# The second MLP in two passes, with the output product from seven block products

**Profiler page.** One profiled execution on the slowest core, in us unless ns is written; L12 is line 12 of the kernel. 1 busy time (PEld: TensorE's weight loads), 2 busy tenths in 40 slices (PEclk: granted clock), 3 DMA queues, 4 the chain that ended last, 5 costly groups with the idle time before them and its releaser, 6 DMA issues.

```text
span 1431.1 us, 23493 instructions
## 1 busy us (share of the span) xinstructions
PE 1400.2 (98%) x8732; PEld 1305.2 (91%) x8732; DVE 955.8 (67%) x1545; ACT 728.0 (51%) x1306; POOL 52.8 (4%) x52
## 2 busy tenths in 40 slices
PE   7899999999999999999999999999999999999999
PEld 5889999999999999999889989898998989899897
DVE  5887767677776779888948374563878557484652
ACT  4665565555656435455636355363655526263450
POOL 5420000000000030000000000000000000000000
PEclk9999999999999999999999999999999999999999
DMA  9332332322231235453311201012241221303112
GB/s 248 84 100 66 93 104 64 92 84 84 67 109 59 70 108 193 177 199 107 144 53 47 78 22 66 37 51 71 92 154 38 96 74 59 116 29 119 51 38 66
DMA packets 124822, 129.11 MB, mean 90 GB/s; under 512 B 52032, under 2 KB 88896, under 8 KB 124736
## 3 DMA queue, kind: packets, MB, share of 16 engines
q1 hardware_dynamic: 121536, 126.77, 27.3%
q10 hardware_dynamic: 3200, 1.18, 0.3%
HBM read 85.46 MB, written 42.47 MB: 89 GB/s over the span
## 4 chain that ended last, share of the span: by engine, by line
PE 60%; DVE 3%; ACT 1%; issue 1%; DVEq 0%
PE pair L776 23%; PE pair L562 10%; PE pair L856 9%; PE pair L855 9%; PE pair L854 9%; DVE block_sb L1795 1%; ACT win_hi L1145 0%; DVE y_lo L1560 0%; DVE win_lo L1529 0%; DVE g_lo L1801 0%; DVE h_sum L1477 0%; ACT u_sb L1226 0%; DVE win_sum L1522 0%; DVE win_sum L1520 0%; DVE win_sum L1524 0%
## 5 line engine op out<-in xcount | busy, mean ns | idle before, releaser
L562 PE MATMUL pair<-x_hi,w_hi 128*128 128x288 f32 x1008 | 304.0, 302 | 12.9 <-DVE h_sb L1440 3.6
L562 PE MATMUL pair<-x_lo,w_hi 128*128 128x288 f32 x1008 | 298.0, 296 | 0.0
L562 PE MATMUL pair<-x_hi,w_lo 128*128 128x288 f32 x1008 | 297.1, 295 | 0.0
L776 PE MATMUL pair<-y_hi,win_hi 128*128 128x384 f32 x672 | 226.5, 337 | 3.7 <-ACT u_sb L1226 1.1
L776 PE MATMUL pair<-y_hi,win_lo 128*128 128x384 f32 x672 | 225.6, 336 | 0.0
L776 PE MATMUL pair<-y_lo,win_hi 128*128 128x384 f32 x672 | 225.4, 335 | 0.0
L856 PE MATMUL pair<-wo_hi,g_lo 128*128 128x512 f32 x576 | 224.9, 391 | 0.0
L855 PE MATMUL pair<-wo_lo,g_hi 128*128 128x512 f32 x576 | 224.7, 390 | 0.0
L854 PE MATMUL pair<-wo_hi,g_hi 128*128 128x512 f32 x576 | 224.1, 389 | 0.1
L562 PEld LDWEIGHTS pair<-x_hi,w_hi 128*128 128x128 f32 x1008 | 189.4, 188 | 20.6 <-issue 5.6
L562 PEld LDWEIGHTS pair<-x_hi,w_lo 128*128 128x128 f32 x1008 | 190.2, 189 | 0.0
(11 more groups left out here) (153 smaller groups left out, 2067.1 us busy)
## 6 DMA issues: line engine op xcount, KB each, us to landing
y_raw<-y_scratch SPq DMA_DIRECT2D x12, 1536.0 KB, 6.8
h_scratch<-h_sb SPq DMA_DIRECT2D x24, 576.0 KB, 3.7
h_raw<-h_scratch SPq DMA_DIRECT2D x6, 2304.0 KB, 8.5
y_scratch<-y_sb SPq DMA_DIRECT2D x12, 768.0 KB, 4.3
part_scratch<-out_sb SPq DMA_DIRECT2D x36, 256.0 KB, 2.0
out_sb<-part_scratch SPq DMA_DIRECT2D x36, 256.0 KB, 2.8
out_dram<-out_sb SPq DMA_DIRECT2D x36, 256.0 KB, 2.3
q_in<-in_q_dram SPq DMA_DIRECT2D x60, 144.0 KB, 2.7
```

Source lines behind the costliest of these rows:

```text
L562: mm = nc.tensor.matmul(bank, w[:, kt, :], m[:, kt, :], start=start and kt == 0 and n == 0, stop=kt == kts - 1 and n == 2, skip_group_chec ...
L776: mm = nc.tensor.matmul(bank, wt[i][:, w, kt, :], mt[:, m, kt, :], start=start and kt == 0 and n == 0, stop=stop and kt == KH - 1 and n == ...
```

**Old kernel.**

- median of three runs: 1436.3 us
- the profiled execution: 1433.37 us, span 1431.1 us
- TensorE busy: 1400.2 us (98%), 8732 matmuls
- VectorE busy: 955.8 us (67%)
- ScalarE busy: 728.0 us (51%)
- granted TensorE clock, mean of the span: 0.996 of full
- HBM read, written: 85.46 MB, 42.47 MB

**Computes.**

```python
def _attn_ref(q, k, v, g_norm):            # q, k, v: 8 x 8 x 576 x 64
    kv = np.einsum('bhsd,bhse->bhde', k, v)
    out = np.einsum('bhsd,bhde->bhse', q, kv)
    rms = np.sqrt(np.mean(out * out, axis=-1, keepdims=True) + 1e-06)
    return (out / rms * g_norm).astype(np.float32)

def _moe_ref(x, w1, w2, w3, w_out):        # 4608 tokens, 512 -> 768 -> 512
    h = np.maximum(np.maximum(x @ w1, x @ w2), x @ w3)
    return (h @ w_out).astype(np.float32)

def _moe2_ref(x, w_in, w_out, s, b):       # 4608 tokens, 512 -> 2048 -> 512
    h = x @ w_in
    r = np.maximum(h, 0.0)
    g = s * (r * r) + b
    return (g @ w_out).astype(np.float32)
```

**Patch.** Pass one forms g for all 2048 hidden units, in 48 steps (six chunks of 768 tokens, eight groups of 256 units, the seven block products as before). The rectification is merged into VectorE's squaring, ScalarE applies s and b, and g goes unsplit, in rows of 768 tokens, to a scratch tensor in HBM. Pass two reads g back for 18 tiles of 256 tokens. For each, VectorE forms four block sums, ScalarE and VectorE split seven blocks of 128 x 1024, and the output product is taken from seven block products of 24 matmuls: g stationary, 256 columns of w_out's blocks moving. The partial output in HBM is gone. y's blocks rotate through twelve places, so that the next chunk's are made before the present chunk ends. The loops of the second MLP are unrolled. Beside this, some steps of the first two stages change their order on ScalarE, VectorE and GpSimd.

```diff
-    HALVES = 2
-    ITS = HALVES * NCH
-    NP = FF2 // (2 * P * HALVES)
-    SLOTS = 2 * NP
-    TT = CT // P
-    ACCS = 3
-    B11, B21, B22, T1, T3, T2, T4 = range(7)
...
+    NP = FF2 // (2 * P)
+    STEPS = NP * NCH
+    YS = 12
+    B11, B21, T2, T1, T4, T3, B22 = range(7)
     Y_OF = {1: B11, 2: B21, 3: B22, 4: T4, 5: T1, 6: T2, 7: T3}
-    BLOCKS = [(1, 1, 0)]
-    for _i in range(1, NP):
-        BLOCKS += [(2, 2, _i - 1), (1, 1, _i), (2, 1, _i - 1), (1, 2, _i - 1)]
-    BLOCKS += [(2, 2, NP - 1), (2, 1, NP - 1), (1, 2, NP - 1)]
-    PLACE = {block: n for n, block in enumerate(BLOCKS)}
-    NB = len(BLOCKS)
+    Y_PLACE = {k: n + 1 for n, k in enumerate((T1, T2, T4, B11, B21, T3, B22))}
+    ROWS1, ROWS2 = 3, 2
+    TILES = TOK // (2 * P)
+    N2 = DM // 2
+    D11, D21, D22, V1, V3, V2, V4 = range(7)
+    D_OF = {1: D11, 2: D21, 3: D22, 4: V4, 5: V1, 6: V2, 7: V3}
+    DEPTH = [6, 7, 0, 1, 2, 3, 4, 5]
+    G_ORDER = [(A11, 0)]
+    for _t in range(-1, TILES - 1):
+        G_ORDER += [(S1, _t + 1), (S2, _t + 1), (A12, _t + 1), (S3, _t + 1)]
+        G_ORDER += [(A11, _t + 2)] if _t + 2 < TILES else []
...
+            def store_row1(n):
+                c, i = divmod(n, NP)
+                sp.wait_ge(row1_done, n + 1)
+                sp.dma_start(g_dram[:, 6 * c:6 * c + 6, i, :],
+                             row1[n % ROWS1].rearrange("p (a n) -> p a n", n=P)).then_inc(row1_stored[n % ROWS1], 16)
+            def store_row2(n):
+                c, i = divmod(n, NP)
+                sp.wait_ge(row2_done, n + 1)
+                sp.dma_start(g_dram[:, 6 * c:6 * c + 6, NP + i, :],
+                             row2[n % ROWS2].rearrange("p (a n) -> p a n", n=P)).then_inc(row2_stored[n % ROWS2], 16)
...
+                if n > 0:
+                    store_row2(n - 1)
+                if c == NCH - 1 and i > 0:
+                    sp.wait_ge(m_done[3], n)
...
+                if t + 2 < TILES:
+                    sp.wait_ge(g_summed, 4 * (t + 1) + 2)
+                    load_raw(S1, t + 2)
+                    sp.wait_ge(g_summed, 4 * (t + 1) + 3)
+                    load_raw(A11, t + 2)
+                    sp.wait_ge(g_ready, G_PLACE[A12, t + 1])
+                    load_raw(A12, t + 2)
+                if t >= 0:
+                    sp.wait_ge(o21_ready, t + 1)
+                    sp.wait_ge(o22_ready, t + 1)
+                    store_out(t, 1)
+                if t + 2 < TILES:
+                    sp.wait_ge(g_ready, G_PLACE[A22, t + 1])
+                    load_raw(A22, t + 2)
+                if t >= 0:
+                    sp.wait_ge(o11_ready, t + 1)
+                    sp.wait_ge(o12_ready, t + 1)
+                    store_out(t, 0)
+            for i in range(2):
+                sp.wait_ge(out_stored[i], 16 * TILES)
...
-            def product(bank, p, i, start, stop):
-                w, m = WEIGHT[p], Y_OF[p]
-                for kt in range(KH):
-                    terms = ((win_hi, y_hi), (win_hi, y_lo), (win_lo, y_hi))
-                    for n, (wt, mt) in enumerate(terms):
-                        mm = nc.tensor.matmul(bank, wt[i][:, w, kt, :], mt[:, m, kt, :],
-                                              start=start and kt == 0 and n == 0,
-                                              stop=stop and kt == KH - 1 and n == 2, skip_group_check=True)
-                return mm
...
+            def product(bank, p, n, start):
...
+                w, k = WEIGHT[p], Y_OF[p]
+                hi, lo, _ = y_block(c, k)
                 if i == 0:
-                    pe.wait_ge(y_ready, 4 * it + 1)
-                if first and i < 2:
-                    pe.wait_ge(y21_ready, NE * (NCH - 1) + i + 1)
-                else:
-                    pe.wait_ge(r_ready, NB * it + PLACE[(2, 1, i - 2)] + 1 if i >= 2 else
...
-            def out_part(it, half, tt, slots, wo2_half=None):
...
-                    pe.wait_ge(g_ready, NB * it + PLACE[(s % 2 + 1, tok, s // 2)] + 1)
-                    if wo2_half is not None and s % 2 == 0:
-                        pe.wait_ge(wo2_ready, NP * wo2_half + s // 2 + 1)
-                    a_hi, a_lo = g_hi[:, s, toks], g_lo[:, s, toks]
-                    nc.tensor.matmul(bank, a_hi, wo2_hi[:, s, :], start=(s == 0), stop=False, skip_group_check=True)
-                    nc.tensor.matmul(bank, a_hi, wo2_lo[:, s, :], start=False, stop=False, skip_group_check=True)
-                    mm = nc.tensor.matmul(bank, a_lo, wo2_hi[:, s, :], start=False, stop=(s == SLOTS - 1),
-                                          skip_group_check=True)
-                    if s == SLOTS - 1:
-                        mm.then_inc(acc_done, 1)
...
-                    if tt == TT - 1 and not last:
-                        product_1(it + 1, 0, 1 if swap else half, swap_in=swap)
-                        product_2(it + 1, 0)
-                    out_part(it, half, tt, range(SLOTS), new)
-            product_1(0, 0, 0)
-            product_2(0, 0)
+                product(y_ps[n % 2], 3, n, False)
+            product_1(0)
+            product_2(0)
             pe.wait_ge(y12_ready, NE * NCH)
-            iterations(pe, iteration)
...
+                product_6(n)
+                if n > 0:
+                    products_4_3(n - 1)
+                product_5(n)
+                if n + 1 < STEPS:
+                    product_1(n + 1)
+                product_7(n)
+                if n + 1 < STEPS:
...
+            def out_product(bank, p, t, start):
+                k, m = WEIGHT[p], D_OF[p]
+                pe.wait_ge(g_ready, G_PLACE[k, t])
+                for place, j in enumerate(DEPTH):
+                    if p == 1 and t == 0:
+                        pe.wait_ge(wo2_ready, place + 1)
+                    terms = ((g_hi, wo2_hi), (g_hi, wo2_lo), (g_lo, wo2_hi))
+                    for n, (g, w) in enumerate(terms):
+                        mm = nc.tensor.matmul(bank, g[k][:, j, :], w[j][:, m, :], start=start and place == 0 and n == 0,
+                                              stop=place == NP - 1 and n == 2, skip_group_check=True)
+                mm.then_inc(b_done[p], 1)
...
+            for t in range(TILES):
+                if t >= 2:
+                    pe.wait_ge(o12_ready, t - 1)
+                elif t == 1:
+                    pe.wait_ge(c21_ready, STEPS - 1)
+                out_product(out_y[t % 2], 5, t, True)
+                pe.wait_ge(bs1_copied, t + 1)
+                out_product(out_x[t % 2], 6, t, False)
+                if t > 0:
+                    pe.wait_ge(o11_ready, t)
+                else:
+                    pe.wait_ge(c12_ready, STEPS - 1)
+                out_product(out_z, 2, t, True)
+                pe.wait_ge(bu2_copied, t + 1)
+                out_product(out_x[t % 2], 7, t, False)
+                if t + 1 < TILES:
+                    out_product_1(t + 1)
+                pe.wait_ge(bu3_copied, t + 1)
+                out_product(out_x[t % 2], 4, t, False)
+                pe.wait_ge(o22_ready, t + 1)
+                out_product(out_y[t % 2], 3, t, False)
...
-            for step in "T0 O0 T1 S0 O1 T2 S1 O2 T3 S2 O3 X0 S3 X1".split():
+            for step in "T0 O0 T1 S0 O1 T2 S1 O2 T3 O3 X0 S2 S3 W2 X1".split():
                 if step[0] == "X":
                     round_x(0, int(step[1]))
+                elif step[0] == "W":
+                    round_w(int(step[1]))
                 else:
                     attention(step, 0, (steady, second)[int(step[1]) % 2], 2)
             copy_ts1(0, 0, 0)
...
+            def copy_c21(n):
+                act.wait_ge(m_done[4], n + 1)
+                if n >= ROWS2:
+                    act.wait_ge(row2_stored[n % ROWS2], 16 * (n // ROWS2))
+                nc.scalar.activation(row2[n % ROWS2][:, 0:W], x_ps[n % 2], ACT.Copy).then_inc(c21_ready, 1)
+            def finish_row1(n):
+                act.wait_ge(row1_squared, n + 1)
+                nc.scalar.activation(row1[n % ROWS1][:, :], row1[n % ROWS1][:, :], ACT.Identity, bias=b_col,
+                                     scale=s_col).then_inc(row1_done, 1)
+            def finish_row2(n):
+                act.wait_ge(row2_squared, n + 1)
+                nc.scalar.activation(row2[n % ROWS2][:, :], row2[n % ROWS2][:, :], ACT.Identity, bias=b_col,
+                                     scale=s_col).then_inc(row2_done, 1)
...
+            def round_g(k, t):
+                if k in g_sum:
+                    act.wait_ge(g_summed, 4 * t + (S1, S3, S2, S4).index(k) + 1)
+                else:
+                    act.wait_ge(raw_in[k], 16 * (t + 1))
+                if t > 0:
+                    act.wait_ge(b_done[{w: p for p, w in WEIGHT.items()}[k]], t)
+                elif k == A11:
+                    act.wait_ge(m_done[1], STEPS)
+                else:
+                    act.wait_ge(m_done[3], STEPS)
...
+            for n in range(STEPS):
+                c, i = divmod(n, NP)
+                copy_u2(n)
```

(180 more changed lines are left out.)

684 lines of the change are left out of this document (326 added, 358 removed).

**Effect.** Change in run time: -0.35%.

The kernel takes 1430.45 us (median of six runs, 1429.2 to 1434.01) against 1435.95 us before in the same sessions: a ratio of 0.9965, 95% interval 0.9955 to 0.9975. It is faster by 5.5 us, where 22 were forecast. The profiled execution took 1430.39 us, with a span of 1428.5.

The account below looks back on a forecast made before the run. TensorE was taken to bound the second MLP, its time being matmul count times start distance. 1436.3 - 28.8 (output matmuls) + 5 (wait at the change of passes) + 2 (weight-preparing steps) = 1414.5 us; likeliest 1414, range 1405 to 1431.

Parts of the forecast that it names:

- the stage: Second MLP: TensorE bounds it, its matmuls following one another without a gap that matters.
- the main term: Second MLP's output product: 3024 matmuls of 256 columns at 0.120 us replace 1728 of 512, 28.8 us less.
- one wait of 5 us: Change of passes: TensorE waits about 5 us while VectorE squares and sums before splitting the second block.
- the reordered start: First stages' changed order of steps: worth nothing in the forecast's sum.
- The rival: Output product: stationary-block change keeps each matmul at 0.1325 us, kernel about 1452 us; chance of slower by over 0.2%: 0.10.
- The 2 us for the steps that also prepare weights: Pass one: weight-preparing steps fill VectorE to about 7.5 us against TensorE's 7.3, 2 us added.

**Why the prediction was wrong in size.**

The forecast was 1414 us, 22 us less than before. The measured gain is 5.5 us (1430.45 against 1435.95). The direction, the stage and the main term were right. The step that failed is the overlap at the change from the first pass to the second, called the border here: the forecast gave it one wait of 5 us. The main cause of the missing gain is that it cost far more: from 980 to 1100 us the kernel lost 22.5 us beyond the regular distances of its matmuls (0.1735 us with 384 columns, 0.120 with 256) against 0.6 before. A wait for a load, ahead of the border, that the forecast did not have makes up 7.5 us of this, which a run shows; the rest is a serial chain that the trace shows and no run took away. Beside this, the reordered start, put at nothing, cost about 3 us.

- **The main term held.** The forecast took 0.227 us for an output matmul of 512 columns, drew a line through the distances at 288 and 512 columns, and got 0.120 us at 256 (the line itself gives 0.119): 362.9 us for 3024 matmuls against 391.7 for 1728, 28.8 us less. Measured: 0.120, with 2503 matmuls in 300 us (0.1199). The step from eight to seven products was worth what was computed. The Trainium skill gives an isolated distance of N/2.4 + 2.5 ns (TensorE: Matmul & The Clock Gate, Back-to-back issue gap); the estimate by it is 109 ns for 256 columns, and the trace has 120.
- **The rival did not happen.** It said that a change of the stationary block might not go below 0.1325 us, which would have made 1452 us. At 0.120 no such floor shows. The Trainium skill (TensorE: Matmul & The Clock Gate, LDWEIGHTS) has the load of the stationary operand at P/1.2 ns, so as an estimate 107 ns for 128 columns. The trace does not show that figure: its weight loads last 193 ns on the mean, overlap one another, and start every 0.120 us.
- **A wait for a load was left out. It is the largest single cost that a run took away.** The forecast counted VectorE's work in each step of the last chunk and compared it with TensorE's; it did not look at when the loads of w_out are issued. The first two are issued in the very step whose VectorE work needs them, and VectorE, which works in program order, stood 4.4 and 0.8 us in front of them while the addition that TensorE needed next was queued behind. TensorE lost 5.0 us in one wait, and ran at half the clock until 1006.2 us, 4 us beyond it. With these two loads issued one step sooner and nothing else changed, the kernel took 1423.68 us, 7.5 us less by the ratios (0.9913 against 0.9965). In the traces TensorE's waits around the border fell from 15.9 to 9.7 us; its time at half the clock stayed 13.6 us and only moved, so the gain came from the waits.
- **The border of the passes was too cheap.** The forecast had one wait of 5 us, for the split of the second block behind squares and sums. That wait exists and is 3.6 us, but it has company. Even with the loads sooner there are 1.6 and 2.4 us ahead of the border, 1.2 for the split of the first block and 0.9 behind; with the 3.6 that is 9.7 us of waits, and the matmuls at half the clock add some 6.6. Together the kernel with the early loads still loses 16.3 us there, where the forecast had 5. The trace shows a serial chain: w_out's last block is summed, rounded and split, then the first block of g, the last squares, four sums and seven splits, then the second tile's load into a buffer that the last but one of them frees, its sum, and a copy in ScalarE's queue behind the rounding of it. No run took this chain away. Moving the squares out of the way made the kernel 3.0 us slower. With w_out's sums on GpSimd it took 1423.9 against 1423.68 us, but there the last block of w_out came as late as before, since GpSimd needed 6.1 us for its four sums and VectorE 1.8; so how much VectorE's load matters stays open.
- **Half the clock is not always a cost.** With 55 more matmuls, whose results nobody reads, in the border's waits, the clock stayed at its upper level but for 3.4 us, and the kernel took 1424.43 us against 1423.68: TensorE only reached the next wait sooner, 3.0 us for ScalarE's copy. With the copy moved ahead as well it took 1421.06 us, and with the copy moved and no filled matmuls 1422.1. So keeping the clock up was worth about 1 us at most in these runs (0.7 by the ratios of the last two), though with the early loads alone 13.6 us of the border ran at the lower level.
- **The start was not worth nothing.** The forecast gave the reordered steps of the first stages 0 us. In the traces the first MLP began its products 5 us sooner and its output product 5 us later than before. With that order alone put back the kernel took 1428.64 us, 3.2 us less by the ratios (0.9943 against 0.9965, at the edge of the intervals); with this and the early loads together it took 1420.89 us, 10.6 us less, so the two add. Up to 130 us TensorE stood equally long with both orders (18.8 and 18.6 us) but was at half the clock for 20.5 us with the new one, 13.7 with the old one put back and 10.2 before. That is what differs in the traces; which of the moved steps brings it about was not taken apart.
- **The 2 us for the steps that also prepare weights** came out in size, and not for the stated reason. In the first 79 us of the second MLP 8.4 us were lost against 7.0 before, but 3.3 us of it TensorE waited for ScalarE, and 1.2 for VectorE, whose fill was the forecast's reason.
- **In return the rest of the second MLP ran a little closer to the regular distances.** From there on and outside the border 0.5 us were lost, against 2.4 before. Before, this is spread over some 2700 matmuls, each at most 0.012 us late; what causes it is open.

The traces add up. In the second MLP the matmuls are worth 28.8 us less; the border costs 21.9 more, the first steps 1.4 more and the rest 1.9 less. That makes 7.4 us less, as measured. The start in the two traces costs 4.8 us, and their spans differ by 2.6. The medians differ by 5.5, mostly since the profiled execution of the kernel before was 2.6 us shorter than its median and that of the changed kernel was not. With the 3.2 us that the runs give for the start, 1435.95 becomes 1431.8, 1.3 us above the measured 1430.45, which the intervals cannot tell from nothing. Of the 17 us by which the border passed its forecast the late loads are 6.2 in the traces and 7.5 by the ratios. How much of the rest could be had was not settled; the best of the runs stood at 1420.89.

**What to carry to other kernels.**

A count of an engine's work per step against TensorE's is half of the estimate. The other half is when each load in that engine's queue is issued, since an operation that waits for a transfer holds everything queued behind it: here two waits of 4.4 and 0.8 us became 7.5 us of the kernel. Where a kernel is split into passes, write down the chain from the last operand that the second pass needs to the second tile's first product, buffer by buffer, and price its length, not its first wait. And before a low clock is treated as a cost, ask who sets the pace in that stretch.

**What the runs showed of the hardware that was not expected.**

- Keeping the clock up with filled matmuls gained nothing where VectorE set the pace (granted 0.60 to 0.72 without them and 1.00 with them; 1423.68 us without and 1424.43 with).
- While GpSimd made w_out's sums, many operations of VectorE took longer: six of the eight splits of 128x1792 took 2.56 us, as at 1037.63, and two 2.03, as at 1042.54 us when GpSimd was done; a squaring of 128x768 took 1.52 against 0.95. Not all did: the squaring at 1036.75 us kept its 0.96. GpSimd's own subtractions of 128x256 took from 0.73 to 2.4 us. Part of what GpSimd took off VectorE was lost in this way.

```profile
1034.73 1.52 DVE L1928 SCALAR_TENSOR_TENSOR row<-row 128x768 f32<-128x768 f32 x1 [1.00 <-ACT row L1316]
...
1036.75 0.96 DVE L1920 SCALAR_TENSOR_TENSOR row<-row 128x768 f32<-128x768 f32 x1
1037.63 2.56 DVE L1934 TENSOR_TENSOR wo_lo<-wo_sum,wo_hi 128x1792 fp32r<-128x1792 f32 x1
...
1042.54 2.03 DVE L1934 TENSOR_TENSOR wo_lo<-wo_sum,wo_hi 128x1792 fp32r<-128x1792 f32 x1 [1.88 <-ACT wo_hi L1286]
...
1045.61 0.95 DVE L1928 SCALAR_TENSOR_TENSOR row<-row 128x768 f32<-128x768 f32 x1
```
